# Forming the first dense layer of five row chunks from seven half-size block products, with weight sums kept in DRAM

**Profile.** How to read it: one execution, slowest core, us unless ns; L and a number is a source line. 1 busy time by engine, 2 the same in 40 slices (tenths; PEclk the granted TensorE clock), 3 DMA queues, 4 the chain that set the end, 5 groups by cost and what they waited for, 6 DMA issues and landing times.

```text
span 1058.3 us, 18495 instructions
## 1 busy us (share of the span) xinstructions
PE 1044.0 (99%) x5854; PEld 898.4 (85%) x5855; DVE 679.9 (64%) x1507; ACT 469.0 (44%) x975; POOL 285.5 (27%) x374
## 2 busy tenths in 40 slices
PE   8999999999999999999999999999999999999997
PEld 7999999888888888888888887888988998899996
DVE  7899999866687568758857767976752223622223
ACT  6888888755433343343333335335442222421222
POOL 6888888501000000000000000431332232322222
PEclk9999999999999999999999999999999999999999
DMA  6677788525220010002002001002372101311100
GB/s 201 206 210 215 203 253 260 181 80 161 80 80 1 1 49 32 1 0 80 1 1 81 1 1 39 5 22 81 129 257 74 60 31 51 109 53 60 39 20 21
DMA packets 57358, 90.71 MB, mean 86 GB/s; under 512 B 11470, under 2 KB 40526, under 8 KB 57168
## 3 DMA queue, kind: packets, MB, share of 16 engines
q1 hardware_dynamic: 50816, 75.17, 22.4%
q0 software_dynamic: 6208, 14.40, 4.1%
q10 hardware_dynamic: 272, 0.39, 0.2%
HBM read 70.86 MB, written 21.69 MB: 87 GB/s over the span
## 4 chain that ended last, share of the span: by engine, by line
PE 92%; POOL 3%; issue 1%; DMA 1%; DVE 1%; ACT 0%; DVEq 0%; ACTq 0%; POOLq 0%; SPq 0%
PE twin L1868 25%; PE bank L1918 13%; PE twin L1918 13%; PE twin L1990 12%; PE twin L2005 12%; PE bank L1790 6%; PE bank L1769 2%; PE twin L1757 2%; PE twin L1756 2%; PE bank L1797 2%; POOL k_lo L659 1%; PE bank L1956 1%; POOL qs L661 1%; PE bank L1807 1%; DMA raw_k<-k_twice 1%
## 5 line engine op out<-in xcount | busy, mean ns | idle before, releaser
L730 POOL DMA_INDIRECT list_scratch<-entry,slot_i x24 | 26.9, 1121 | 471.6 <-DVE slot_i L1490 460.4
L1868 PE MATMUL twin<-x_hi,w_hi 128*128 128x512 f32 x380 | 151.1, 398 | 0.0
L1868 PE MATMUL twin<-x_hi,w_lo 128*128 128x512 f32 x380 | 150.4, 396 | 0.0
L1868 PE MATMUL twin<-x_lo,w_hi 128*128 128x512 f32 x380 | 150.4, 396 | 0.0
L1990 PE MATMUL twin<-xg_both,w_hi 128*128 128x256 f32 x768 | 140.2, 282 | 1.8 <-issue 0.8
L1616 DVE SCALAR_TENSOR_TENSOR g_lo<-twin,g_hi 128x256 fp32r<-128x256 f32 x96 | 40.7, 424 | 143.8 <-ACT g_hi L1040 143.6
L1990 PEld LDWEIGHTS twin<-xg_both,w_hi 128*128 128x128 f32 x768 | 121.8, 188 | 8.6 <-issue 2.2
L1004 ACT ACTIVATE turns<-turns 128x512 f32<-128x512 f32 x96 | 60.7, 633 | 131.9 <-DVE turns L1393 131.9
L1375 DVE CUSTOM_DVE_ANT_0 whole<-y_sb,raw 128x512 f32<-128x512 f32 x160 | 109.8, 686 | 1.9
L996 ACT ACTIVATE turns<-twin 128x512 f32<-128x512 f32 x95 | 56.7, 596 | 117.2 <-PE twin L1868 117.1
L1990 PE MATMUL twin<-xg_both,w_lo 128*128 128x256 f32 x384 | 107.2, 279 | 0.0
(11 more groups left out here) (247 smaller groups left out, 2416.8 us busy)
## 6 DMA issues: line engine op xcount, KB each, us to landing
raw<-w_expert SPq DMA_DIRECT2D x24, 512.0 KB, 4.8
raw_q<-q_twice SPq DMA_DIRECT2D x31, 384.0 KB, 3.7
raw<-w_dense SPq DMA_DIRECT2D x16, 512.0 KB, 4.5
raw_k<-k_twice SPq DMA_DIRECT2D x16, 448.0 KB, 3.8
raw_k<-k_twice SPq DMA_DIRECT2D x16, 416.0 KB, 4.7
v_sb<-v_n SPq DMA_DIRECT2D x16, 384.0 KB, 4.2
xT_scratch<-x_stage SPq DMA_DIRECT2D x16, 384.0 KB, 3.8
x_raw<-xT_scratch SPq DMA_DIRECT2D x6, 1024.0 KB, 5.5
```

The source lines that it names most:

```text
L1868: last = pe.matmul(hidden_bank(c, f)[:, :], a[:, w], b[:, k, :], start=k == 0 and x == 0, stop=k == KD - 1 and x == 2)
```

**Starting point.**

| | before |
|---|---|
| median of 3 runs | 1059.99 us |
| the profiled execution's own time | 1060.04 us |
| its span in the profile | 1058.3 us |
| TensorE matmul busy | 1044.0 us (99%) |
| VectorE busy | 679.9 us (64%) |
| ScalarE busy | 469.0 us (44%) |
| GpSimd busy | 285.5 us (27%) |
| granted TensorE clock | 1.0 |

**Task.**

```
attn_out = attention with 4 sinks and a window of 128   # 4 x 8 heads, 768 rows, head size 64
x = attn_out as (3072, 512)
h = x @ w_in                    # 512 x 2048: the first dense layer
x = (h * cos(h)) @ w_out        # 2048 x 512
logits = x @ w_gate + modality_bias[modality_id]
e_idx = argmax(logits, axis=1)  # one of 8 experts for each row, gate_w its softmax share
out[mask] = gate_w[mask] * (relu(x[mask] @ w1[e]) @ w2[e])   # 512 -> 1024 -> 512, for each e
```

**Change tried.** For chunks 1 to 5 (`NCH - 1` of them) the first dense layer is computed for a pair of hidden blocks at a time. A pair is 256 hidden columns; with the 512 inner rows and the 512 token rows cut in halves it is a 2x2 by 2x2 block product, and the change computes it by seven products of half-size blocks instead of eight (Strassen's scheme in the variant of Winograd). Each of the seven is 6 matmuls with 256 columns (2 inner blocks, 3 products of parts): 42 for a pair. The products run one at a time, each followed by `down` for one output bank, and `down` follows three blocks behind.

Four sums of weight blocks are needed for each pair. In chunk 0 GpSimd makes them (`add_weights`, 4 operations for each pair, in place in `raw`), for which four pieces of `w_dense` are loaded a second time; ScalarE and VectorE split them, and GpSimd's queue stores them to DRAM. From chunk 1 on, one of the four lies in the place of the original weights in SBUF that are no longer used, and these places are refilled from DRAM for each pair (`load_sums`, 2 loads of 512 KB, two pairs in rotation).

Sums of the rows of x are made by GpSimd (4 operations a chunk), and x is split in seven parts instead of four (of 512 columns each). Intermediate sums that TensorE accumulates in a bank are copied out by ScalarE (4 copies of 256 columns a pair) and completed by VectorE (3 additions of 256 columns a pair), in SBUF (`h_sb`).

For these chunks ScalarE adds the rounding constant (a new operation of 512 columns a block), and VectorE makes the fraction in one scalar_tensor_tensor instead of a tensor_scalar and a tensor_tensor. The gate rows for the logits are loaded one expert at a time into a part of `raw`, since the rest of `raw` holds parts of x. The second batch of ranks and slots, and the loads of the first expert's weights, come later in the program than before; `dynamic_dma_scratch_size=8192` is set.

```diff
+            def load_sums(N):
+                j, s = N % NP, N % 2
+                if N < 2:
+                    sp.wait_ge(hidden_done, FB1 // 2 * (N + 1))
+                else:
+                    sp.wait_ge(product_done, PRODUCTS * (N - 2) + 5)
...
+                for i, w in enumerate((w_hi, w_lo)):
+                    to = w[:, 0:EP * PIECE].rearrange("p (j q n) -> p j q n", q=4, n=HALF)[:, 4 * s:4 * s + 4, 2, :]
+                    sp.dma_start(to.bitcast(F32), sums_dram[j, i].rearrange("p (q n) -> p q n", n=HALF)).then_inc(ring_loaded[s], 16)
# PE
+            def product(N, i):
+                c, p = N // NP + 1, N % NP
+                own, ring = p * PIECE, [(4 * (p % 2) + q) * PIECE + 2 * HALF for q in range(4)]
+                at, to, fresh = ((own, XP_BANK, True), (ring[3], Z_BANK, True), (ring[0], XP_BANK, False), (ring[1], Z_BANK, False),
+                                 (ring[2], XP_BANK, False), (own + HALF, own_bank(N), True), (own + 3 * HALF, XP_BANK, False))[i]
...
+                if 2 <= i <= 4:
+                    pe.wait_ge(part_copied, 4 * N + i - 1)
...
+                hi, lo = x_part(i)
+                for k in range(2):
+                    w = slice(at + k * P, at + (k + 1) * P)
+                    for x, (a, b) in enumerate(((w_hi, hi), (w_hi, lo), (w_lo, hi))):
+                        last = pe.matmul(to, a[:, w], b[:, k, :], start=fresh and k == 0 and x == 0, stop=k == 1 and x == 2,
+                                         skip_group_check=not fresh)
+                last.then_inc(product_done, 1)
+            def pair(N):
+                n = FB1 + 2 * N - 3
+                for i in range(PRODUCTS):
+                    product(N, i)
+                    down_rows(n + i // CT, i % CT)
+                down_rows(n + 1, CT - 1)
# ACT
+            def make_whole(n):
+                act.wait_ge(turns_made, n + 1)
+                act.wait_ge(frac_made, n)
+                act.activation(whole[:, :], turns[:, :], ACT.Copy, bias=ROUND).then_inc(whole_made, 1)
+            def copy_part(N, i):
...
+                act.wait_ge(product_done, PRODUCTS * N + product + 1)
+                act.activation(pair_half(N, b, half), source, ACT.Copy).then_inc(part_copied, 1)
# DVE
+            def add_part(N, i):
...
+                dve.tensor_tensor(to, to, source, ALU.add).then_inc(quarter_made, 1)
# POOL, once for each of the 8 pairs of hidden blocks
+            def add_weights(m):
...
+                pool.tensor_tensor(q[3], q[2], q[3], ALU.add).then_inc(sum_step, 1)
+                pool.tensor_tensor(q[2], q[0], q[2], ALU.subtract).then_inc(sum_step, 1)
...
+                pool.tensor_tensor(q[0], q[3], q[0], ALU.subtract).then_inc(sum_step, 1)
...
+                pool.tensor_tensor(q[1], q[1], q[0], ALU.subtract).then_inc(sum_step, 1)
# PE, after the last pair
-            for f, t in ((FB1 - 2, 0), (FB1 - 2, 1), (FB1 - 2, 2), (FB1 - 1, 0), (FB1 - 1, 1), (FB1 - 1, 2)):
+            for t in range(CT):
+                last_down(FB1 - 3, t)
+            ranks(1, RANKS)
+            for f, t in ((FB1 - 2, 0), (FB1 - 2, 1), (FB1 - 2, 2), (FB1 - 2, 3), (FB1 - 1, 0), (FB1 - 1, 1), (FB1 - 1, 2)):
                 last_down(f, t)
             pe.wait_ge(slots_made, 2)
             last_turn(0)
-            last_down(FB1 - 2, 3)
             last_down(FB1 - 1, 3)
```

More of the change, by code:

```diff
@@ L99, in build_program @@
         w_lo = sb("w_lo", [P, 2 * EP * PIECE], F32R)
+        with ExitStack() as b:
+            raw_r = sb("raw_r", [P, 4, PIECE], F32R, where=b)
         raw = sb("raw", [P, 4, PIECE])
@@ L171, in build_program @@
                 x_lo = sb("x_lo", [P, KD, CH], F32R, where=b)
+            with ExitStack() as b:
+                x_zone = sb("x_zone", [P, 4, PIECE], F32R, where=b)
             late = sb("late", [P, 2 * KD, CH], where=a)
@@ L175, in build_program @@
             frac = cosine = turns
-            g_sb = sb("g_sb", [P, CH], where=a)
+            g_sb = dump = sb("g_sb", [P, CH], where=a)
+            with ExitStack() as b:
+                sum_hi = [sb(f"sum_hi{i}", [P, PIECE], F32R, where=b) for i in range(2)]
+            h_sb = sb("h_sb", [P, 4, CH], where=a)
             g_hi = [sb(f"g_hi{i}", [P, CH], F32R, where=a) for i in range(3)]
@@ L179, in build_program @@
             y_sb = sb("y_sb", [P, CT, D], where=a)
+            with ExitStack() as b:
+                sum_lo = sb("sum_lo", [P, PIECE], F32R, where=b)
             xg = sb("xg", [P, TT // P, D], where=a)
@@ L317, in build_program @@
         x_lo_made = sem("x_lo_made")
+        x_sums_made = sem("x_sums_made")
+        sum_step = sem("sum_step")
+        sum_hi_made = sem("sum_hi_made")
+        sum_lo_made = sem("sum_lo_made")
+        sum_stored = [sem(f"sum_stored{i}") for i in range(2)]
+        ring_loaded = [sem(f"ring_loaded{i}") for i in range(2)]
+        product_done = sem("product_done")
+        part_copied = sem("part_copied")
+        quarter_made = sem("quarter_made")
+        rows_done = sem("rows_done")
         hidden_done = sem("hidden_done")
@@ L332, in build_program @@
         y_stored = sem("y_stored")
-        y_sb_free = sem("y_sb_free")
         y_turned = sem("y_turned")
-        gate_rows_loaded = sem("gate_rows_loaded")
+        gate_row_loaded = [sem(f"gate_row_loaded{i}") for i in range(2)]
         early_logits = sem("early_logits")
@@ L420, in build_program, with hidden_bank, raw_piece, sums_of @@
         H_BANK, Y_BANK = bank[0:2], bank[2:6]
-        def hidden_bank(c, f):
-            return bank[6] if isinstance(c, int) and c == 0 and f == 2 else H_BANK[f % 2]
+        def hidden_bank(f):
+            return bank[6] if f in (2, FB1 - 1) else H_BANK[f % 2]
+        SUMMED = (5, 7, 9, 11, 16, 17, 18, 19)
+        SUM_AT = {2: 0, 4: 1, 6: 2, 8: 3, 10: 4, 11: 5, 12: 6, 13: 7}
+        QUOTA = [(2 if c > 1 else 0, 2, 5, 5, 5, 5, 5, 3) if c < NCH - 2 else (2 if c == NCH - 2 else 0, 2, 6, 6, 6, 6, 6, 0)
+                 for c in range(1, NCH)]
+        LOGITS_BY = list(itertools.accumulate(q for row in QUOTA for q in row))
+        def raw_piece(n):
+            return ORDER[n] if n < PIECES else n - PIECES
+        def sums_of(j):
+            return j + 4 if j < 4 else j - 4
+        def wait_sums_stored(engine, m):
+            engine.wait_ge(sum_stored[m % 2], 32 * (m // 2) + 32)
+        def x_count(c, i):
+            return KD + PRODUCTS * (c - 1) + i + 1
+        def h_of(n):
+            m = n - FB1
+            return h_sb[:, 2 * (m // 2 % 2) + m % 2, :]
+        def pair_half(N, b, half):
+            return h_sb[:, 2 * (N % 2) + b, HALF * half:HALF * (half + 1)]
+        XP_BANK, Z_BANK = bank[0][:, 0:HALF], bank[1][:, 0:HALF]
+        def own_bank(N):
+            return bank[7][:, 0:HALF] if N < PAIRED - NP else bank[1][:, HALF:]
         LAST_TURN = [bank[6], bank[7], bank[4], bank[5]]
@@ L576, in _ @@
             sp.dma_start(bias_sb[:, :, :].rearrange("p m e -> p (m e)"), modality_bias.partition_broadcast(P)).then_inc(const_loaded, 16)
[L577 to L582, removed]
+            for j in range(PIECES, PIECES + 4):
+                load_dense(j)
+            load_sums(0)
+            load_sums(1)
+            wait_sums_stored(sp, 7)
+            row = 0
+            while row < 2:
+                load_gate_row(row)
+                row += 1
+            for N in range(PAIRED):
+                c, p = N // NP + 1, N % NP
+                if N + 2 < PAIRED:
+                    load_sums(N + 2)
+                if p == 1:
+                    store_chunk(c - 1)
+                    if c + 1 < NCH:
+                        load_chunk(c + 1)
+                while row < NE * (NCH - 1) and LOGITS_BY[N] >= CT * (row - 1):
+                    assert LOGITS_BY[N] <= CT * row
+                    load_gate_row(row)
+                    row += 1
             def load_piece_of(e, r, f):
+                if isinstance(r, int) and r == 0 and f < 3:
+                    sp.wait_ge(product_done, PRODUCTS * (PAIRED - 1) + f + 1)
+                if isinstance(r, int) and r == 0 and f == 3:
+                    sp.wait_ge(early_logits, CT * NE * (NCH - 1))
                 at_least(sp, ew_lo_made, EP * r + f - 3)
@@ L722, in _ @@
                 pool.dma_start(list_dram[:, :].rearrange("(h p n) w -> h p (n w)", h=2, p=P)[half], empty_list).then_inc(list_filled, 16)
+            for m in range(4, 8):
+                add_weights(m)
+                if m == 5:
+                    add_rows(1)
+                store_weights(m)
+            add_last_rows(1)
+            for c in range(2, NCH):
+                add_rows(c)
+                add_last_rows(c)
             def list_tokens(batch, together=None):
@@ L1022, in _, with upper_sums, upper_x @@
-            for c in range(NCH):
-                dense(c)
+            def upper_sums(m):
+                act.wait_ge(sum_step, 4 * m + 4)
+                if m >= 2:
+                    wait_sums_stored(act, m - 2)
```

(219 more changed lines are left out.)

329 lines of the change are left out of this document (176 added, 153 removed).

**After the run.** Run time went up by 2.9%.

The changed kernel takes 1090.76 us (median of 4 runs, 1090.25 to 1091.69) against 1059.99 us: 1.029 times as long, with a 95% interval of 1.0272 to 1.0308. The profiled execution took 1090.25 us, its span is 1088.3 us (before 1058.3, so 30.0 us more).

What follows compares the result with a forecast made beforehand. The prediction took TensorE to bound the dense stage, busy 89.60 of 89.60 us in a chunk. Its terms, -25 + 6 + 3 + 4 = -12 us, with some chance of more hiding, led to 1046 us, range 1034 to 1065 us.

Steps and rivals of the forecast that it cites:

- a schedule that might hide more: Whole kernel: beyond the summed -12 us, the prediction allowed some chance of more hiding, without giving a size.
- four terms: Whole kernel: -25 us of matmuls, +6 us of waits in pairs, +3 us at the chunk turn, +4 us after the last pair.
- What the seven products saved: First dense layer on TensorE: a pair falls from 5.60 to 4.97 us, 25 us over the 40 pairs.
- the weight sums in chunk 0 hide behind TensorE: Chunk 0: making the weight sums should hide behind TensorE, with no time added for them in the sum.
- the turn from chunk 0 to chunk 1: Where chunk 0 turns into chunk 1: TensorE was expected to stand still for 3 us.
- 6 us of waits in the pairs: The 40 pairs: TensorE stands still 0.1 to 0.2 us a pair, waiting for copies inside each pair.
- its way to the other side: Pairs: VectorE, at 82%, falls behind 0.8 us or more each, giving back 32 us; kernel 1070 us; slower overall had chance 0.18.
- 69 us of work in a chunk of 84.6 us: VectorE in one chunk: about 69 us with the additions and splits, so by busy time it fits in 84.6 us.
- The loads of the sums, 1 MB a pair: Pairs: the 1 MB of loads a pair should hide behind TensorE.
- After the last pair: End of the pairs: 4 us, since the last two blocks, the second ranks and the slots come later.

**Why the prediction was wrong.**

The prediction was 1046 us, in a range up to 1065 us, and faster with a chance of 0.77. The kernel takes 1090.76 us, 30.8 us more than before, where the terms of the prediction add up to 12 us less (1048 us; the forecast is 2 us lower, for a schedule that might hide more). Two of its four terms were far too small.

**What the seven products save was right.** The prediction had 25 us (a pair from 5.60 to 4.97 us of first-layer matmuls). A pair without waits takes 10.55 us against 11.20 us before: 0.65 us, or 26 us over 40 pairs. TensorE's busy time fell by only 10.2 us. Of the difference, 3.1 us are two hidden blocks at the lower clock, and in the stretch of the pairs the record has TensorE busy for 434.1 us, where pairs without waits would take 423.2 us; the rest was not taken apart. That total would have misled, the single pair does not.

**The step that failed first: that the weight sums in chunk 0 hide behind TensorE.** The prediction put the sums at nothing, without a working, and set 3 us for the turn from chunk 0 to chunk 1. It is 26.8 us, and this is the main cause of the outcome: by the sum below, the kernel would be some 4 us slower without it. The first product of chunk 1 begins at 310.34 us, and TensorE had done the same work before at 283.56 us. Of the 26.8 us, 12.3, 3.0 and 4.9 us are idle time of TensorE ahead of hidden blocks 13 and 14 (of 16, counted from 0) and of the first product; 3.5 us came in small steps up to block 12; and 3.1 us are two hidden blocks that took 4.3 and 4.4 us instead of 2.8 us, after the waits, with the clock at its lower level of 1.2 GHz for part of them (the mean granted clock was 0.58 from 280 to 290 us). What it left out is that the split of each sum stands between two hidden blocks in the programs of ScalarE and VectorE, which run in order. So one late piece of weights, from which GpSimd makes the fifth sum, stops the whole chunk: ScalarE stood 11.9 us for that sum. The piece landed at 277.4 us, because its load was issued behind that of the bias, which alone held SyncE for 11.52 us, and because the DMA engines were 0.97 busy from 260 to 270 us.

- With the three small loads (gate weights, modality numbers, bias) issued later, the first product began at 306.94 us and the kernel took 1087.67 us: the DMA engines were still full, and the piece was there 3.4 us earlier.
- With the piece also issued ahead of x of chunk 1, and the routing list emptied later, the first product began at 300.97 us and the kernel took 1081.22 us. So 9.4 us of the 26.8 us were the order of transfers alone, and TensorE's wait ahead of block 13 fell from 12.1 to 2.6 us.
- With GpSimd's additions for the last four sums left out as well, it began at 293.14 us: 7.8 us more. (That run also cut the logits short, which begin only behind the first product.)
- The last 9.6 us remain. They hold the 3.5 us of small steps, and the splits and stores of the sums, the sums of x and the lower clock, which were not taken apart. One part can be read in the changed kernel: while GpSimd sums x, four instructions of VectorE from 286.93 us on take 7.1 us, where the same ones take 3.6 us elsewhere in chunk 0, and TensorE's wait ahead of block 14 follows them.

**The second: 6 us of waits in the pairs.** It is about 25 us: the 40 pairs take 448.45 us, where 40 times 10.55 and about 1.2 us for ranks and turned rows make 423.2 us. They ate the saving, and in this stretch the kernel runs as fast as before (449.2 us). The prediction named the mechanism as its way to the other side (VectorE, waiting in order, falls behind) and even nearly its size (0.8 us a pair; it is 0.63 us), but gave slower a chance of only 0.18, since 69 us of work in a chunk of 84.6 us seemed to leave room. (Its terms for that way, -25 + 32 + 3 + 4, make 1074 us, not the 1070 us it gave.) VectorE was busy for 355 of the 448.5 us (79%), with each step of a block waiting for ScalarE and each copy of a product waiting behind one of these steps. With the transfers moved and VectorE's logits cut to 16 of 512 columns in as many instructions, 39 pairs took 422.2 us; with the transfers moved alone they took 436.4 us, and in the changed kernel 435.4 us. So somewhat over half of the waits hang on VectorE's load alone. With a bank of its own for a product that shares one in chunk 5, the kernel took 1.4 us less by the medians. With ScalarE's copy ahead of the scaling of the next block in the last pair of four chunks it took 2.0 us less: these pairs fell by 1.7 us each, and the next ones rose by 1.0 us. The rest of the waits in the pairs was not attributed. The loads of the sums, 1 MB a pair, did hide, as predicted: in the pairs no wait of TensorE is for a load.

**After the last pair** the prediction had 4 us. It is 2.9 us up to the first expert product (TensorE stands 2.4 us for `g_lo` of block 14) and 1.1 us after it, so this term was right in size.

Together: +26.8 - 26.0 + 25.3 + 2.9 + 1.1 = 30.1 us, and the span grew by 30.0 us.

**What to carry to other kernels.**

When work is added to engines that are not the bottleneck, busy share is not enough: look at where in their in-order programs the new step stands, and what it waits for. A step that waits for a DMA between two blocks stops all blocks behind it, here 12 us at once. Such a load has to be issued ahead of big transfers and of loads whose issue holds the queue, and its landing time has to be read off, not assumed. A saving of 0.65 us on 11.2 us is lost when a helper at 79% stands in a ring of waits with the bottleneck, and taking work off that helper gave more (13.2 us) than moving single waits (2.0 and 1.4 us).

**What the runs showed of the hardware.**

**A small load that holds its queue.** The bias is 8 KB, and its issue took 11.52 us (9.17 us before the change, where nothing urgent stood behind it). It follows the load of the modality numbers, 3072 rows of 8 bytes. With both loads issued 35 us or more later, behind the same neighbour, it still took 5.06 to 8.17 us in four runs. SyncE's queue in the kernel before:

```profile
249.63 0.61 SPq L575 DMA_DIRECT2D mod_i<-modality  x1
250.29 9.17 SPq L576 DMA_DIRECT2D bias_sb<-modality_bias  x1
```

That the time belongs to the many small rows of the load ahead was not tried by itself.

**GpSimd and VectorE slow each other.** While GpSimd summed x of chunk 1 in the changed kernel, its addition of 512 columns took 2.28 us. In the run without additions for the last sums it took 1.28 us; there VectorE ran only its product with the cosine beside it, 0.69 us, which reads one operand from PSUM, where TensorE puts its results, and one from SBUF. VectorE's rounding took 1.51 us instead of 0.42 us, and its subtraction 1.64 instead of 0.69 us:

```profile
287.55 2.28 POOL L849 TENSOR_TENSOR xg<-x_raw 128x512 f32<-128x512 f32 x1
...
290.84 1.51 DVE L1651 TENSOR_SCALAR whole<-turns 128x512 f32<-128x512 f32 x1
292.38 1.64 DVE L1653 TENSOR_TENSOR turns<-turns,whole 128x512 f32<-128x512 f32 x1
```

The Trainium skill, page "SBUF — State Buffer", section "SBUF: two separate sides", has it that the two engines share a pair of ports, which VectorE needs in its modes with two ports or for two inputs in SBUF (the latter only against a GpSimd instruction that reads SBUF), and that whoever takes it first holds it for the whole instruction while the other stops. The rows agree: the extra 1.0 us on either side is about the length of one instruction of the other (0.7 to 1.3 us), and the product with only one operand in SBUF slowed nobody.

**The clock.** After 12.1 us without a matmul, the next 12 of 512 columns took 4.32 us instead of 2.80 us: the first came 0.43 us apart, the last 0.23 us. The mean granted clock from 280 to 290 us was 0.58. In the kernel before the granted clock was 1.00 from 202 to 310 us.
